# Attention and two expert layers: another order for the last chunk and tile 1, table reads between full and short tiles, row blocks of a second-layer tile in the order 0, 1, 3, 2

**Profile.** How to read it: one execution, slowest core, us unless ns; L and a number is a source line. 1 busy time by engine, 2 the same in 40 slices (tenths; PEclk the granted TensorE clock), 3 DMA queues, 4 the chain that set the end, 5 groups by cost and what they waited for, 6 DMA issues and landing times.

```text
span 1451.5 us, 33323 instructions
## 1 busy us (share of the span) xinstructions
PE 1423.4 (98%) x11385; PEld 1242.6 (86%) x11385; DVE 970.1 (67%) x2425; ACT 775.7 (53%) x1556; POOL 264.6 (18%) x301
## 2 busy tenths in 40 slices
PE   9999999999999999999799999999999999999996
PEld 7888888889888898888789999998888888888886
DVE  8888888889888888888576677675333333333333
ACT  7677767677767677766254444444333333333332
POOL 1011111111111111111322222226112121211212
PEclk9999999999999999999899999999999999999999
DMA  5311030211321112032455556344111121111111
GB/s 124 103 53 46 30 103 29 68 31 44 103 66 36 36 52 70 31 112 59 162 164 161 171 171 200 116 161 130 53 44 55 35 73 44 44 45 44 56 35 40
DMA packets 77960, 116.04 MB, mean 80 GB/s; under 512 B 19035, under 2 KB 57443, under 8 KB 77820
## 3 DMA queue, kind: packets, MB, share of 16 engines
q1 hardware_dynamic: 59148, 55.14, 13.6%
q0 software_dynamic: 18672, 59.09, 11.9%
HBM read 82.19 MB, written 33.82 MB: 80 GB/s over the span
## 4 chain that ended last, share of the span: by engine, by line
PE 96%; issue 1%; DVE 1%; ACT 0%; POOL 0%; POOLq 0%; ACTq 0%; DVEq 0%
PE pO L1660 35%; PE pS L1981 11%; PE pO L1989 10%; PE pS L1649 10%; PE pO L1798 8%; PE pS L1809 6%; PE pO L1991 5%; PE pM L1981 4%; PE pM L1809 2%; PE pT L1969 1%; PE pO L1669 1%; PE pT L1852 1%; PE pM L1727 1%; PE pT L1712 1%; PE pO L1831 1%
## 5 line engine op out<-in xcount | busy, mean ns | idle before, releaser
L774 ACT ACTIVATE R<-pS 128x512 f32<-128x512 f32 (+1 forms) x400 | 213.5, 588 | 168.0 <-PE pS L1649 168.0
L1660 PE MATMUL pO<-AH,VH 64*128 64x512 f32 (+1 forms) x1520 | 297.5, 383 | 0.0
L1660 PE MATMUL pO<-AL,VH 64*128 64x512 f32 (+1 forms) x1520 | 297.1, 382 | 0.0
L1660 PE MATMUL pO<-AH,VL 64*128 64x512 f32 (+1 forms) x1520 | 297.1, 382 | 0.0
L1228 DVE TENSOR_TENSOR AL<-A,AH 128x512 fp32r<-128x512 f32 (+1 forms) x400 | 272.2, 680 | 13.7
L783 ACT ACTIVATE A<-R 128x512 f32<-128x512 f32 (+1 forms) x400 | 227.3, 626 | 0.0
L1989 PE MATMUL pO<-VL,AH 128*128 128x512 f32 x632 | 226.8, 398 | 0.0
L1226 DVE CAST AH<-A 128x512 fp32r<-128x512 f32 (+1 forms) x400 | 168.6, 421 | 39.4 <-ACT A L783 39.3
L610 POOL DMA_INDIRECT token_rows<-xrow,dest x80 | 84.7, 1058 | 519.3 <-issue 514.3
L1991 PE MATMUL pO<-VL,AL 128*128 128x256 f32 x632 | 177.3, 281 | 0.0
L1660 PEld LDWEIGHTS pO<-AH,VH 64*128 64x128 f32 x1520 | 146.9, 184 | 24.3 <-issue 0.2
(11 more groups left out here) (290 smaller groups left out, 2373.1 us busy)
## 6 DMA issues: line engine op xcount, KB each, us to landing
raw<-in_w_dram POOLq DMA_DIRECT2D x22, 1024.0 KB, 7.4
A<-token_rows SPq DMA_DIRECT2D x20, 536.0 KB, 3.8
uT<-in_u_dram SPq DMA_DIRECT2D x16, 512.0 KB, 3.7
AH<-token_rows SPq DMA_DIRECT2D x16, 402.0 KB, 4.0
xrow<-token_rows SPq DMA_DIRECT2D x15, 402.0 KB, 7.5
A<-in_w2t_dram POOLq DMA_DIRECT2D x8, 512.0 KB, 5.9
token_rows<-pad_row SPq DMA_DIRECT2D x8, 402.0 KB
raw<-in_z_dram SPq DMA_DIRECT2D x24, 128.0 KB, 3.7
```

Of the source, the lines that this page charges most:

```text
L774: s_.activation(R[k % 2][:, 0:n], pS[k % 2][:, 0:n], ACT.Relu, scale=1.0 / S).then_inc(relu_done, 1)
L1660: last = t_.matmul(pO[:, (KD * r + d) * QW:(KD * r + d) * QW + n], vv[rows, vo + k * D + d * P:vo + k * D + (d + 1) * P], a[k % NBUF][rows ...
```

**Timings so far.**

| what | before |
|---|---|
| median time | 1453.75 us |
| profiled execution | 1453.03 us, its span 1451.5 us |
| TensorE (PE) busy | 1423.4 us, 98% of the span |
| VectorE / ScalarE / GpSimd busy | 970.1 / 775.7 / 264.6 us |
| chain that ended last | PE 96%, issue 1%, VectorE 1% |
| longest wait of PE | 7.4 us, before L1852, the transposes of tile 1 |
| xrow load, to landing (median) | 7.5 us |
| last matmul ends / last scatter issued | 1439.97 us / 1443.51 us |

**Task.**

```python
# B, S, D, DQ = 4, 2496, 256, 64;  E, F = 8, 1024;  N = B * S = 9984
scores = (1.0 / S) * np.matmul(z, z.transpose(0, 2, 1))
x = (u * np.matmul(np.maximum(scores, 0.0) ** 2, v)).reshape(N, D)
# first expert layer, for the rows with x @ w_skip > 0 (the others keep x)
logits = x @ w_gate; e = argmax(logits); g = softmax(logits)[e]
out = x + g * (np.maximum(x @ w1[e], 0.0) @ w2[e])
# second expert layer, for all rows
logits = out @ w_gate2 + modality_bias[modality_id]; e = argmax(logits); g = softmax(logits)[e]
result = g * (np.maximum(out @ w1_2[e], 0.0) @ w2_2[e])
```

**Modification.**

`load_x` waits for the tile's transposes before it loads the tile's `xrow`. The first pad is issued before the totals are read. The two halves of `w2t` for expert 1 leave in the order 1, 0, and those for expert 2 wait until tile 1's rows have landed. ScalarE copies the second half of the last chunk's rows right after the exponentials, and TensorE transposes that half before the prefix sums. Tile 1's two transposes stand together before step 7 of tile 0's second layer, in two banks (`pO[:, 2 * QW:3 * QW]` is the second, on all three engines). TensorE reads the tile bounds of the next expert between its full and its short tile, and those of the first two in steps 5 and 6 of tile 0. VectorE adds the prefix to the base before it sums the exponentials. The row blocks of a second-layer tile are finished and stored in the order 0, 1, 3, 2. Hunks that only repeat these edits are left out.

```diff
@@ -50,6 +50,7 @@
 BANK = (0, 2, 1, 3)
 SHORT = 2
 SHORT2 = 3
+BLOCKS = (0, 1, 3, 2)
 CAP = N + TT2
 SPARE = 3 * P
 BIG = 1 << 20
@@ -446,6 +447,7 @@
                             sp.dma_start(xin, rows).then_inc(q.x_loaded, 16)
                             if keep:
                                 par = sp.snap(t % 2, min_val=0, max_val=1)
+                                sp.wait_ge(q.x_transposed, t + 2)
                                 sp.wait_ge(q.y_out, t)
                                 sp.dma_start(tile_rows(par), rows).then_inc(q.x_kept, 16)
                             return
@@ -484,14 +486,17 @@
                         else:
                             sp.dma_start(xs[ds(at, rows), :], pad_row[0:rows, :]).then_inc(padded, 16)
 
+                    if ph == 0:
+                        pad(0, rows_in)
                     total = sp.value_load(cum[0:1, ph, E:E + 1], min_val=0, max_val=64)
                     lo = 1
                     for at in range(E):
                         hi = end_of(sp, ph, at)
-                        with sp.If(lo < hi):
-                            pad(at, rows_in)
-                        with sp.Else():
-                            pad(at, 1)
+                        if ph or at:
+                            with sp.If(lo < hi):
+                                pad(at, rows_in)
+                            with sp.Else():
+                                pad(at, 1)
                         def rows_complete():
 
                             sp.wait_ge(pv_done, NBUF + KT * CHUNKS)
@@ -573,9 +578,9 @@
                 pool.dma_start(stage1, w1[ds(e, 1), :, :].rearrange("o (k p) f -> p (o k) f", p=P)).then_inc(w1_loaded, 16)
                 pool.dma_start(stage2, w2[ds(e, 1), :, :].rearrange("o (f p) d -> p (o f) d", p=P)).then_inc(w2_loaded, 16)
 
-            def load_w2t(e):
-
-                for kd in range(KD):
+            def load_w2t(e, halves_=range(KD)):
+
+                for kd in halves_:
                     pool.dma_start(w2t_raw[e % 2][kd], w2t[e, kd * P:(kd + 1) * P, :]).then_inc(w2t_loaded[e % 2], 16)
 
             def split_low(turn_, slot):
@@ -651,15 +656,17 @@
             row_meta(CHUNKS)
             scatter_chunk(CHUNKS)
             wait(pv_done, NBUF + KT * CHUNKS)
+            load_w2t(1, (1,))
             wait(PH[1].x_transposed, 2)
-            load_w2t(1)
+            load_w2t(1, (0,))
             wait(gcols_made, 1)
+            wait(PH[0].x_loaded, 32)
             load_w2t(2)
 
             def scatter_out(t):
 
-                for s_ in range(SUB2):
-                    wait(PH[1].y2_out, SUB2 * t + s_ + 1)
+                for n, s_ in enumerate(BLOCKS):
+                    wait(PH[1].y2_out, SUB2 * t + n + 1)
                     g_.indirect_dma_start(out, bass.IndirectOffsetOnAxis(tok_at2[:, s_:s_ + 1], 0), xrow[:, s_, 0:D], None,
                                           bounds_check=N - 1, oob_is_err=False).then_inc(PH[1].stored, 16)
 
@@ -865,10 +872,10 @@
             xrow_half(CHUNKS, 0)
             copy_gcols(0)
             exp_chunk(CHUNKS)
+            xrow_half(CHUNKS, 1)
             lead_high(2)
             gpart_split_high(0)
             lead_high(3)
-            xrow_half(CHUNKS, 1)
             lead_high(4)
             lead_high(5)
             take_lead2(0)
@@ -880,7 +887,7 @@
                 q = PH[ph]
 
                 take_x(1, 0, pT)
-                take_x(1, 1, pT)
+                take_x(1, 1, pO[:, 2 * QW:3 * QW])
                 copy_gcols(1)
                 act.wait_ge(cum_ready, ph + 1)
                 total = act.value_load(cum[0:1, ph, E:E + 1], min_val=0, max_val=64)
@@ -969,8 +976,8 @@
 
                 def low_part(t, par, s):
 
-                    act.wait_ge(q.y_made, SUB2 * t + s + 1)
-                    if s == 0:
+                    act.wait_ge(q.y_made, SUB2 * t + BLOCKS.index(s) + 1)
+                    if s == BLOCKS[0]:
                         act.wait_ge(first.stored, STORED + 16 * SUB * total0)
                         act.wait_ge(q.stored, STORED + 16 * SUB2 * t)
                     s_.activation(xrow[:, s, 0:D], pO[:, s * QW + D:(s + 1) * QW], ACT.Copy,
@@ -1472,16 +1479,17 @@
                         dve.wait_ge(q.step, n[0])
 
                     T = SUB
+                    dve.wait_ge(q.prefix, idx)
+                    step(v_.tensor_tensor(rank[:, 0:T, 0:E], ranks[:, 0:T, :], base[:, None, E:GR].to_broadcast([P, T, E]), ALU.add))
+                    v_.tensor_tensor(base[:, E:GR], ranks[:, T, :], base[:, E:GR], ALU.add).then_inc(q.base, 1)
                     dve.wait_ge(q.exp, idx)
                     step(v_.tensor_reduce(den[:, 0:T, 1], ex[:, 0:T, 1, :], AX.X, ALU.add))
+                    step(v_.tensor_tensor(rank[:, 0:T, 0:E], rank[:, 0:T, 0:E], oh[:, 0:T, E:GR], ALU.mult))
                     step(v_.tensor_scalar(den[:, 0:T, 1], den[:, 0:T, 1], 1e-9, None, ALU.add))
                     dve.wait_ge(q.staged, idx + 1)
                     v_.reciprocal(x2s[:, :, GATE], den[:, 0:T, 1]).then_inc(q.step, 1)
                     n[0] = n[0] + 1
-                    dve.wait_ge(q.prefix, idx)
-                    step(v_.tensor_tensor(rank[:, 0:T, 0:E], ranks[:, 0:T, :], base[:, None, E:GR].to_broadcast([P, T, E]), ALU.add))
-                    step(v_.tensor_tensor(rank[:, 0:T, 0:E], rank[:, 0:T, 0:E], oh[:, 0:T, E:GR], ALU.mult))
-                    v_.tensor_tensor(base[:, E:GR], ranks[:, T, :], base[:, E:GR], ALU.add).then_inc(q.base, 1)
+                    dve.wait_ge(q.step, n[0])
                     step(v_.tensor_reduce(dest_f[:, 0:T], rank[:, 0:T, 0:E], AX.X, ALU.add))
                     v_.tensor_tensor(dest[:, 0:T], dest_f[:, 0:T], take[:, 0:T, 1], ALU.add).then_inc(q.dest, 1)
 
@@ -1561,8 +1569,8 @@
                     dve.wait_ge(q.stored, STORED + 16 * SUB2 * t)
                     dve.wait_ge(q.x_kept, t + 2)
                     v_.tensor_copy(tok_at2[:, :], marks[:, ds(par, 1), :, 1:2].rearrange("p o s m -> p (o s m)"))
-                    for s in range(SUB2):
-                        dve.wait_ge(q.y_low, SUB2 * t + s + 1)
+                    for n, s in enumerate(BLOCKS):
+                        dve.wait_ge(q.y_low, SUB2 * t + n + 1)
                         v_.scalar_tensor_tensor(out=xrow[:, s, 0:D], in0=pO[:, s * QW:s * QW + D], scalar=marks[:, ds(par, 1), s, 0:1].rearrange("p o m -> p (o m)"),
                                                 in1=xrow[:, s, 0:D], op0=ALU.mult, op1=ALU.add).then_inc(q.y2_out, 1)
                     dve.wait_ge(q.y2_out, SUB2 * t + SUB2)
@@ -1841,15 +1849,17 @@
                     last = t_.transpose(gate_banks(e)[1][:, q * P:(q + 1) * P], gcols[:, q * P:(q + 1) * P], ident[:, :])
                 last.then_inc(gpart_turned, 1)
 
-            def transpose_in(t, kd):
+            def transpose_in(t, kd, bank=None):
 
                 q = PH[0]
                 if kd == 0:
                     pe.wait_ge(q.x_loaded, 16 * t + 16)
                     pe.wait_ge(q.base, t)
-                pe.wait_ge(q.xt_split, 2 * t + kd)
+                if bank is None:
+                    bank = pT
+                    pe.wait_ge(q.xt_split, 2 * t + kd)
                 for s in range(SUB):
-                    last = t_.transpose(pT[:, s * P:(s + 1) * P], xin[:, s, kd * P:(kd + 1) * P], ident[:, :])
+                    last = t_.transpose(bank[:, s * P:(s + 1) * P], xin[:, s, kd * P:(kd + 1) * P], ident[:, :])
                 last.then_inc(q.x_transposed if kd else q.x_half, 1)
 
             pe.sem_inc(PH[0].h_used, NF)
@@ -1862,9 +1872,9 @@
             gate_columns(0)
             pe.wait_ge(o_summed, 2 * CHUNKS + 2)
             layer1(0, 2, TT)
+            route_rows(CHUNKS)
             prefixes(CHUNKS)
             gate_parts(0)
-            route_rows(CHUNKS)
             layer1(0, 3, TT)
             for f in range(QT, NF):
                 pe.wait_ge(PH[0].h_split, 4 + f - 3)
@@ -1873,16 +1883,22 @@
                     pe.wait_ge(xrow_copied, 2 * CHUNKS + 2)
                     turn_lead2(0)
             pe.wait_ge(gpart_low, 1)
+            def tile_ends(at):
+
+                return end_of(pe, 0, at), pe.value_load(full_to[0:1, 0, at:at + 1], min_val=0, max_val=64)
+
             for f in range(NF):
+                if f == 5:
+                    pe.wait_ge(cum_ready, 1)
+                    first_ends = tile_ends(0)
                 if f == 6:
+                    second_ends = tile_ends(1)
+                if f == 7:
                     pe.wait_ge(PH[1].xt_split, 2)
+                    pe.wait_ge(PH[0].xt_split, 2)
                     transpose_in(1, 0)
-                if f == 7:
-                    pe.wait_ge(cum_ready, 1)
-                    first_end = end_of(pe, 0, 0)
-                    first_full = pe.value_load(full_to[0:1, 0, 0:1], min_val=0, max_val=64)
+                    transpose_in(1, 1, pO[:, 2 * QW:3 * QW])
                     gate_columns(1)
```

(26 more changed lines are left out.)

**After the run.** Change in run time: +1.1%.

The changed kernel takes 1469.55 us (four runs, 1468.01 to 1471.39) against 1453.53 us before (1453.3 to 1454.01): a ratio of 1.011, 95% interval 1.0093 to 1.0128. It is slower by 16.0 us. The profiled execution took 1469.26 us, its span is 1467.7 us.

What follows compares the result with a forecast made beforehand. TensorE was taken to bound the kernel around tile 1, except for one hole. Sum: 1453.75 - 5.6 (hole) - 2.9 (clock) - 0.4 (table reads) = 1444.9 us; predicted 1445.0 us, range 1442.0 to 1449.5.

Steps and rivals of the forecast that it cites:

- What I counted for the wait: At tile 1, holding `xrow` until the transposes relieves the `xin` load sharing the DMA engines; no cost in the sum.
- its one danger: In each of 15 tiles `xrow` lands too late for the sums: 0.9 us each, 13.5 us, ending near 1458 us.
- The hole before tile 1: TensorE's idle time before tile 1's first transpose, first expert layer, shrinks from 7.44 to about 1.8 us, 5.6 less.
- The clock: After the hole before tile 1, a hole of 1.8 us should keep the clock, giving back 2.9 us.
- The table reads: Earlier table reads take perhaps 0.4 us off the 1.12 us gaps before short tiles.
- The end of the kernel: Four last scatters paced by GpSimd; the new block order gives 0.2 us at most, counted as nothing.

**Why the prediction was wrong.**

The prediction was 1445.0 us, a gain of over 8 us; the kernel lost 16.0. **The main cause is the wait that makes each tile's `xrow` load stand until the tile is transposed.** Put alone into the kernel before it took 1470.2 us, 16.8 us slower; taken out of the changed kernel it gave 1451.32 us, 2.1 us faster than before. The failed step is the one that priced this wait:

- **What I counted for the wait.** I saw it as relief for one load of tile 1, and took its one danger to be an `xrow` that lands too late for the sums at the end of its tile, 0.9 us in each of 15 tiles. In the sum it cost nothing. No wait for `xrow` appeared. What I did not follow is the program of SyncE behind the wait. The same engine, in order, then reads tables, issues the next expert's padding, waits until it has landed, and only then issues the next row load. At the switch near 800 us the trace shows it: `xrow` at 799.86, padding at 802.07 and 3.44 us in flight, row load at 806.12, landed at 814.44; TensorE, out of work at 811.49, stood still for 3.07 us. Before, the row load left at 800.18, because the padding had left at 787.33, and landed in 3.6 us. Being late by about 6 us does not stop TensorE by itself (806.12 + 3.6 is 809.7, ahead of 811.49): the row load now leaves behind 2 MB of weights that GpSimd sent at 802.66, and takes 8.3 us. With those weights held back until the row load had landed it took 3.2 us and the six waits were gone, though the time stayed at 1469.83 us, since GpSimd's next scatter then came late instead. Over six switches these waits sum to 13.4 us, and behind two of them the clock fell, at about 1.7 us each. With the wait kept, but the padding issued ahead of it, the kernel took 1454.94 us and the six waits were gone: the padding's place behind the wait, and what the row load ran into for it, cost 14.6 of the 18.2 us between the changed kernel and the one without the wait.
- **The hole before tile 1, right in direction.** I expected it to shrink from 7.44 to about 1.8 us; it measured 2.29. My road there was partly off. I had the padding leave 1 us sooner and the scatter 0.7; they left 0.9 and 0.2 us sooner, but the row load, which waits for both to land, left at 715.21, not at 714.2 (before: 715.06). A weight load now leaves at 709.95, right behind the padding, where the first had left at 711.17; that it slowed them is likely, but no run tried it. The row load did land 3.8 us sooner (about 718.5 against 722.3), and TensorE ran out of work 1.5 us later, mostly for the step of the second layer that now stands ahead of the transposes. The Trainium skill, "DMA: Bandwidth & Descriptors", section "SWDGE vs HWDGE vs iDMA", says that GpSimd's and SyncE's transfers feed different internal queues that each DMA engine serves in turn. No run here shows the queues themselves; the times fit transfers that share the engines. In the kernel before, among four weight loads and with the `xrow` load behind it, the row load took 7.2 us; in the changed kernel, behind two weight loads, 3.3. With the wait of `xrow` taken out it took 4.1, and with the two weight loads not held back either 6.5, so most of the gain was theirs. The wait of `xrow` alone, put into the kernel before, left the hole at 7.49 us.
- **What came behind the hole, missed.** The held-back weight loads left at 719.08, and a gap of 3.58 us opened before tile 1's first product, where it had been 1.12. With the `xrow` wait out the hole was 2.66 us and this gap 3.17; with the loads not held back either, 5.08 and 1.05, and the time was the same within the runs' spread, 1450.29 against 1451.32 us. What TensorE waits for in the gap stays open. So tile 1's first product came 3.4 us sooner (726.97 against 730.38), not 9.
- **The clock, wrong.** I counted 2.9 us back because a hole of 1.8 us should not let the clock fall. It fell: after the hole of 2.29 us the next 4.70 us had a mean of 0.64, and after the gap of 3.58 us another 6.03 us ran at 0.53. A mean c over t us costs (1 - c) x t at full speed: 1.7 + 2.8 = 4.5 us, against 2.9 before. I had concluded from one old hole of 7.44 us that a short one keeps the clock; one hole was too little to say so. By tile 2's first product, 745.46 against 746.59, only 1.1 us of the gain was left.
- **The table reads, under-counted, with a new gap beside them.** I put 0.4 us on them. The gaps of 0.2 to 0.4 us at the switches, 2.2 us in sum, and four waits of 0.2 us for VectorE's prefix sums, 0.7 us, are gone, also in the variants without the `xrow` wait, where no wait for a row load could hide them. Which of the edits removed them was not tried. But a gap before a first product grew from 0.59 us (at 920 us) to 3.33, and to 2.24 and 2.51 in the two variants without the wait. It belongs to the change, since the kernel before with the wait alone kept 0.59; which edit makes it was not tried.
- **The end of the kernel** moved as said: four scatters paced by GpSimd, a gap of 0.50 us between them now 0.31.

**What to carry to other kernels.**

A wait in the program of an engine that issues transfers holds back everything behind it, not only the transfer it stands before: list what that engine issues next, above all a store that a later load must wait for, and put a wait's price at the rarest turn of the loop (here the change of expert) and not at the usual one. When a transfer is held back or comes late, look at what it then runs beside: the row load that left 6 us late would still have come in time here, had no weight load been ahead of it. And where TensorE is 98% busy, a short hole costs its length and can cost a stretch at 1.2 GHz behind it; it did behind five of the seven holes looked at here.

**What the runs showed of the hardware.**

- In the changed kernel the granted clock fell behind a hole of 2.29 us: 1.00 within the hole, 0.64 over the 4.70 us behind it; 0.99 and then 0.69 over 5.44 us behind one of 3.07 us. It did not fall behind holes of 3.41 and 2.85 us in the same run (1.00 over 5.92 and 5.73 us). Two short holes close together (2.29 and 3.58 us) cost more clock than the single one of 7.44 us in the kernel before: 4.5 against 2.9 us of full-speed work, by the estimate (1 - c) x t.
- The same load of 402 KB landed in 3.6 us when it left 2.8 us ahead of 2 MB of weights (800.18), and in 8.3 us when it left 3.5 us behind the first of them (806.12); with the weights held back until it had landed it took 3.2 us.
